# A cumulative complex product on Trainium2: a third plane holds minus the imaginary part, and each step ends in one addition of 96 elements in place of two of 48

## The chip, the cores and the metric

The program runs on one core of a Trainium2 chip. The metric is the device time of one execution in microseconds (us), from the median of the runs. Lower is better.

## The reference, cut to what matters

The first stage is a linear attention whose state decays by a complex factor. The two mixture and dense stages behind it are not touched.

```python
def _attn_ref(q, k, v, a_re, a_im):            # B, H, S, D = 4, 8, 768, 48
    mag = np.sqrt(a_re * a_re + a_im * a_im)
    scale = np.minimum(mag, 0.999) / (mag + 1e-06)
    a_re_n, a_im_n = (a_re * scale, a_im * scale)
    ...
    for t in range(S):
        ar, ai = (a_re_n[:, :, t, :, None], a_im_n[:, :, t, :, None])
        new_re = ar * S_re - ai * S_im
        new_im = ar * S_im + ai * S_re
        kv = np.einsum('bhd,bhe->bhde', k[:, :, t], v[:, :, t])
        S_re, S_im = (new_re + kv, new_im)
        y[:, :, t] = np.einsum('bhd,bhde->bhe', q[:, :, t], S_re)
    return y

def reference(**kwargs):
    x = attention rows, (3072, 384)
    x = _moe_ref(x=x, ...)      # 8 experts, 384 -> 1024 -> 384
    return _moe2_ref(x=x, ...)  # dense, 384 -> 2048 -> 384, leaky 0.01
```

## The kernel before, in words

**Two groups.** `attention` (line 42) cuts the 32 pairs of batch and head into GROUPS = 2 groups of 16, and the 768 steps into 8 chunks of CHUNK = 96. 16 x 8 = 128 pairs of head and chunk lie on the 128 partitions. Each group is one turn of a loop that every engine has (`Fori`), in two stages.

**Stage one: the cumulative product.** The decays of a chunk are multiplied up step by step, all 128 chunks at once. VectorE does it in NP = 8 pieces of PIECE = 12 steps each; `cumulate(s)` (line 385) is one piece. A step is a complex multiplication of 48 numbers: L400 multiplies the last cumulative value by the step's decay in all four combinations (192 elements), L405 subtracts two of the four products (48 elements, the real part) and L407 adds the other two (48 elements, the imaginary part; in the last step of a piece the same addition is L411). Each depends on the one before, so VectorE would stand in wait of its own pipeline. The code fills some of these places with work of other pieces, by hand: `beside(s, slot)` (line 373) is called behind L400 of step l with slot 2l, and behind L407 with slot 2l + 1. What stands in a slot:

- slot 0: `mag2(s + 1)`, L314, the squared magnitude of the next piece's decays
- slot 4: `norm(s - 1)`, L342
- slots 6, 8, 10, 12, 14: `scale_kq(s - 1, ...)`, L356 to L369
- slots 15, 17, 19, 21: `normalise(s + 1, 0 to 3)`: L321, L327, L330 and L334; the last one scales both planes of the next piece's decays in place (2 x 576 elements)

The decays lie in `A`, two planes (real, imaginary) for each of AB = 3 buffers, loaded by SyncE (L191).

**ScalarE beside it.** Its order is written out in the loop at L266: for each s `cum_squares(s - 1)` (L244), `norm_recip(s - 1)` (L250, L252), `roots(s + 1)` (L228 to L239, seven operations that give the scale), `copy_transposes(s - 2)` (L261, six copies out of PSUM) and `squares(s + 2)` (L221, the squares of both planes of a later piece, which `mag2` waits for). Ahead of the loop stand `squares(0)`, `roots(0)`, `squares(1)`.

**TensorE** transposes the scaled q and k of a finished piece (L498). **Stage two** is a loop over the 8 chunks (L510 for TensorE) with scores, states and outputs. Its two buffers are `AT` (scores, written by VectorE at L441) and `KB` (k by time, written by ScalarE at L287); both have memory of their own.

Every wait is on a named semaphore. Waits whose value hangs on the loop's turn need a register operation, which stands in the order of an engine as REGISTER_ALU.

Of the kernel before, what the change touches and what calls it, by code (L numbers as in the profile page):

```python
# [12 lines left out]
P = 128  # L13
# [22 lines left out]
QUAD = 4  # L36
# [5 lines left out]
def attention(nc, q, k, v, a_re, a_im, x_dram, decayed, mem, parts, psum, sem):  # L42
# [14 lines left out]
    vv = v.rearrange("b h (c t) e -> (b h) c t e", t=CHUNK)  # L57
    xv = x_dram.rearrange("(b c t) n -> c t b n", b=B, t=CHUNK)

    A = mem("a", 2 * AB * W).rearrange("p (c a w) -> p c a w", c=2, a=AB)  # L60
    Q, K = (mem(n, 2 * W).rearrange("p (a w) -> p a w", a=2) for n in ("q", "k"))
    cum = mem("cumulative", 2 * PIECE * D2).rearrange("p (a l c d) -> p a l c d", a=2, l=PIECE, c=2)
    qs = mem("q_scaled", 2 * PIECE * D2).rearrange("p (a l c d) -> p a l c d", a=2, l=PIECE, c=2)
    ks = mem("k_scaled", 2 * PIECE * D2).rearrange("p (a l c d) -> p a l c d", a=2, l=PIECE, c=2)
    temps = mem("elementwise", 10 * W)
    squared = temps[:, 0:2 * W].rearrange("p (c w) -> p c w", c=2)
    sqr, sqi, m2, r0, r2, e, u, n2, w0, z = (temps[:, i * W:(i + 1) * W] for i in range(10))
    csq = mem("cumulative_squares", PIECE * D2)
    product = mem("step_product", 2 * D2).rearrange("p (m c d) -> p m c d", m=2, c=2)
# [10 lines left out]
    grown, turned = (temps[:D2, i * NH * D:(i + 1) * NH * D].rearrange("p (h e) -> p h e", h=NH) for i in range(2))  # L80

    high, low, swap = parts
    AT = mem("scores_masked", NH * CHUNK)[:CHUNK].rearrange("p (u h t) -> p u h t", u=NQ, h=QUAD)
    KB = mem("k_by_time", NH * D2)[:CHUNK].rearrange("p (u h d) -> p u h d", u=NQ, h=QUAD)
    xo = mem("x_out", NH * D)[:CHUNK].rearrange("p (b n) -> p b n", b=BG)
    epsilon = mem("epsilon", 1)
    ones = mem("ones_column", 1)
# [20 lines left out]
    s_m2 = sem("mag2_ready")  # L108
    s_rs = sem("roots_ready")
    s_scale = sem("scale_ready")  # L110
    s_cum = sem("cumulative_ready")
    s_csq = sem("cumulative_squared")
    s_norm = sem("norm_ready")
# [24 lines left out]

    DVE_STEPS = NP * (6 + 2 * PIECE - 1) + 2 * (NC - 1)

    MAG2_SLOT, NORM_SLOT, SCALE_SLOTS, NORMALISE_SLOTS = 0, 4, (6, 8, 10, 12, 14), (15, 17, 19, 21)
    NORMALISE, SCALE = len(NORMALISE_SLOTS), len(SCALE_SLOTS)
    assert max(SCALE_SLOTS + NORMALISE_SLOTS) < 2 * PIECE - 1
    TR = 2 * NB * NP + 1
# [1 line left out]
    with nc.Block() as block:  # L148
# [35 lines left out]
        @block.sync  # L184
        def _(sp):
            with sp.Fori(0, GROUPS) as g:
                def load_a(s):

                    sp.wait_ge(s_cum, g * NP + max(s - AB + 1, 0) + START)
                    for c, src in enumerate((arv, aiv)):  # L190
                        sp.dma_start(A[:, c, s % AB], src[bass.ds(g * P, P), s * W:(s + 1) * W]).then_inc(s_aload[s % AB], 16)  # L191

                def load_kq(s):

                    sp.wait_ge(s_kq, g * NP + max(s - 1, 0) + START)
                    for tile, src in ((K, kv), (Q, qv)):
                        sp.dma_start(tile[:, s % 2], src[bass.ds(g * P, P), s * W:(s + 1) * W]).then_inc(s_kqload[s % 2], 16)

                for s in range(AB):
                    load_a(s)  # L200
                for s in range(NP):
                    load_kq(s)
                    if s + AB < NP:
                        load_a(s + AB)

        @block.scalar
        def _(act):
# [6 lines left out]
            with act.Fori(0, GROUPS) as g:  # L214
                steps = counter(g * 6 * NP)

                def squares(s):
                    act.wait_ge(s_aload[s % AB], g * len(range(s % AB, NP, AB)) * 32 + 32 * (s // AB + 1))

                    act.wait_ge(s_m2, g * NP + s + START)  # L220
                    nc.scalar.activation(squared, A[:, :, s % AB], ACT.Square).then_inc(s_asq, 1)  # L221

                def roots(s):

# [12 lines left out]
                    nc.scalar.activation(e, e, ACT.Exp, scale=-1.0).then_inc(s_act, 1)  # L237
                    act.wait_ge(s_act, steps(1))
                    nc.scalar.activation(e, e, ACT.Copy, scale=CAP * 1e-6, bias=-CAP).then_inc(s_rs, 1)  # L239

                def cum_squares(s):
                    act.wait_ge(s_cum, g * NP + s + 1 + START)
# [19 lines left out]

                squares(0)
                roots(0)
                squares(1)
                for s in range(NP + 2):  # L266

                    if 1 <= s <= NP:
                        cum_squares(s - 1)
                        norm_recip(s - 1)  # L270
                    if s + 1 < NP:
                        roots(s + 1)
                    if s >= 2:
                        copy_transposes(s - 2)
                    if s + 2 < NP:
                        squares(s + 2)
                n = 2 * NB * NP
# [28 lines left out]
        def _(dve):  # L306
            for n in (s_cum, s_kq, s_m2, s_scale, s_norm, s_mask):
                dve.sem_inc(n, START)
            with dve.Fori(0, GROUPS) as g:
# [6 lines left out]
                def normalise(s, n):  # L316
# [5 lines left out]
                    elif n < 3:  # L322

                        dve.wait_ge(s_dve, made["u"])
                        if n == 1:

                            nc.vector.scalar_tensor_tensor(u, u, -3.0, r0, ALU.add, ALU.mult).then_inc(s_dve, 1)  # L327
                        else:

                            nc.vector.scalar_tensor_tensor(u, u, -1.0 / CAP, e, ALU.max, ALU.mult).then_inc(s_scale, 1)  # L330
                            return
                    else:
                        dve.wait_ge(s_scale, g * NP + s + 1 + START)
                        nc.vector.tensor_tensor(A[:, :, s % AB], A[:, :, s % AB], u.unsqueeze(1).broadcast_to([P, 2, W]),  # L334
                                                ALU.mult).then_inc(s_dve, 1)
                    made["u"] = steps(1)

                def norm(s):
# [6 lines left out]
                def scale_kq(s, n):  # L345
# [3 lines left out]
                    if n == 0:  # L349
                        dve.wait_ge(s_kqload[s % 2], g * (NP // 2) * 32 + 32 * (s // 2 + 1))  # L350

                        if s >= 2:
                            dve.wait_ge(s_tr, g * TR + 2 * NB * (s - 1) + START)
                        else:
                            dve.wait_ge(s_tr, g * (TR - 1) + START)
                        nc.vector.tensor_tensor(qs[:, s % 2], cum[:, s % 2], qq, ALU.mult)  # L356
                        return
# [26 lines left out]

                def cumulate(s):

                    a = A[:, :, s % AB].rearrange("p c (l d) -> p c l d", d=D)
                    dve.wait_ge(s_dve, made["u"])
                    for l in range(PIECE):
                        now = cum[:, s % 2, l]  # L390
                        if s == 0 and l == 0:
                            nc.vector.tensor_copy(now, a[:, :, 0]).then_inc(s_dve, 1)
# [4 lines left out]
                        if l:  # L397
                            dve.wait_ge(s_dve, ready)

                        nc.vector.tensor_tensor(product, last.unsqueeze(1).broadcast_to([P, 2, 2, D]),  # L400
                                                a[:, :, l].unsqueeze(2).broadcast_to([P, 2, 2, D]), ALU.mult).then_inc(s_dve, 1)
                        ready = steps(1)
                        beside(s, 2 * l)
                        dve.wait_ge(s_dve, ready)
                        nc.vector.tensor_tensor(now[:, 0], product[:, 0, 0], product[:, 1, 1], ALU.subtract)  # L405
                        if l < PIECE - 1:
                            nc.vector.tensor_tensor(now[:, 1], product[:, 0, 1], product[:, 1, 0], ALU.add).then_inc(s_dve, 1)  # L407
                            ready = steps(1)
                            beside(s, 2 * l + 1)
                        else:  # L410
                            nc.vector.tensor_tensor(now[:, 1], product[:, 0, 1], product[:, 1, 0], ALU.add).then_inc(s_cum, 1)  # L411
# [1083 lines left out]
```

## Time and profile before

| | |
|---|---|
| median of 3 runs | 1203.02 us (1201.1 to 1206.52) |
| time of the profiled execution | 1203.06 us |
| its span, first to last instruction | 1201.5 us |
| TensorE busy | 903.8 us (75%) |
| VectorE busy | 580.8 us (48%) |
| ScalarE busy | 405.0 us (34%) |
| mean granted TensorE clock | 0.882 |

The page of the profile gives each engine's busy time as a share of the whole span. The span is a row of stages, so these shares say little of any one of them: the page's 40 slices and a table of busy time by stretch show which engine is full in which stage. "L400" is line 400 of the kernel before. DVE is VectorE, ACT is ScalarE, PE is TensorE. In the timeline each row is the start, the duration, the engine, the line, what is written and read with its shape, and in brackets the idle time ahead of it with what ended it. All buffers of the attention stage are pieces of one allocation with the name `attention`.

### The profile page before, as it was taken

The numbers are of one execution on the slowest core, as the hardware profiler recorded it, in microseconds if no ns is written. First come the engines' busy times: TensorE is split into PE (matmuls) and PEld (weight loads), VectorE is DVE, ScalarE is ACT, GpSimd is POOL, SyncE is SP. The second block draws the span as 40 slices with busy tenths as digits, with TensorE's granted clock in tenths as the row PEclk, the third lists the DMA queues.
The fourth block names the chain that finished last, engine by engine and source line by source line (L and its number), as shares of the span: only waits on it lengthen the run. The fifth ranks groups of instructions, "written<-read, shape, count | busy, mean of one in ns | idle before, by whom it ended". The sixth has DMA issues, their size and how long they took to land. (4 is left out here: it accounts for less than half of the span.)

```text
span 1201.5 us, 16961 instructions
## 1 busy us (share of the span) xinstructions
PE 903.8 (75%) x5689; PEld 764.2 (64%) x5690; DVE 580.8 (48%) x1317; ACT 405.0 (34%) x721; POOL 75.0 (6%) x111
## 2 busy tenths in 40 slices
PE   0222499951223699965789999759999999999998
PEld 0222399951223599932667777548888888888887
DVE  6999935539999645505122121233333343333333
ACT  4566532334765423221012111213222323233222
POOL 1000000000000000000110010150101010000000
PEclk9766599985566799977799999969999999999999
DMA  4121211211221012164575544150110102000000
GB/s 112 66 79 60 79 41 48 53 43 40 79 79 40 1 41 53 39 209 169 198 275 172 206 145 131 39 156 2 35 44 27 53 13 67 1 27 1 27 1 27
DMA packets 45165, 89.47 MB, mean 74 GB/s; under 512 B 4288, under 2 KB 28096, under 8 KB 44704
## 3 DMA queue, kind: packets, MB, share of 16 engines
q1 hardware_dynamic: 35232, 67.66, 16.3%
q0 software_dynamic: 4224, 12.98, 4.2%
q10 hardware_dynamic: 5632, 7.87, 2.1%
q8 instruction: 41, 0.67, 0.2%
q14 instruction: 36, 0.29, 0.1%
HBM read 72.76 MB, written 15.73 MB: 74 GB/s over the span
## 5 line engine op out<-in xcount | busy, mean ns | idle before, releaser
L498 PE MATMUL bank<-attention 128*96 128x128 f32 x384 | 84.7, 415 | 225.2 <-ACT attention L261 136.8
L498 PEld LDWEIGHTS bank<-attention 128*96 128x96 f32 x384 | 73.4, 197 | 235.8 <-ACT attention L261 146.4
L1371 PE MATMUL bank<-dense_xT,w_in_split 128*128 128x512 f32 x864 | 214.5, 393 | 1.4 <-DVE dense_xT L1281 1.4
L1382 PE MATMUL bank<-dense_hT,w_out_split 128*128 128x512 f32 x864 | 211.6, 389 | 0.0
L1300 DVE TENSOR_TENSOR leaky<-low,bank 128x512 f32<-128x512 f32 x96 | 66.0, 688 | 248.1 <-ACT low L1335 248.1
L1371 PEld LDWEIGHTS bank<-dense_xT,w_in_split 128*128 128x128 f32 x864 | 162.1, 189 | 35.2 <-DVE dense_xT L1281 1.8
L1382 PEld LDWEIGHTS bank<-dense_hT,w_out_split 128*128 128x128 f32 x864 | 162.0, 188 | 34.5 <-DVE dense_hT L1303 0.8
L1335 ACT ACTIVATE low<-bank 128x512 f32<-128x512 f32 x96 | 57.4, 598 | 276.1 <-PE bank L1371 276.1
L549 PE MATMUL bank<-attention 96*96 96x96 f32 x512 | 85.9, 249 | 0.2
L551 PE MATMUL bank<-attention 96*96 96x96 f32 x512 | 85.2, 248 | 0.0
L1181 DVE TENSOR_SCALAR expert_hT<-bank 128x128 f32<-128x128 f32 x64 | 18.6, 291 | 118.5 <-PE bank L1123 118.2
L400 DVE TENSOR_TENSOR attention<-attention 128x192 f32<-128x192 f32 x190 | 67.7, 356 | 5.8
L1123 PEld LDWEIGHTS bank<-expert_xT,w_even 128*128 128x128 f32 x384 | 53.0, 202 | 22.6 <-issue 9.9
L1303 DVE TENSOR_TENSOR dense_hT<-leaky,dense_hT 128x512 fp32r<-128x512 f32 x96 | 65.7, 685 | 0.1
L1123 PEld LDWEIGHTS bank<-expert_xT,w_odd 128*128 128x128 f32 x384 | 50.1, 191 | 22.4 <-issue 10.8
L549 PEld LDWEIGHTS bank<-attention 96*96 96x96 f32 x512 | 64.0, 165 | 0.5 <-issue 0.5
L551 PEld LDWEIGHTS bank<-attention 96*96 96x96 f32 x512 | 64.0, 165 | 0.0
L1123 PE MATMUL bank<-expert_xT,w_even 128*128 128x128 f32 x384 | 54.0, 287 | 8.3 <-issue 7.2
L1150 ACT ACTIVATE expert_hT<-bank 128x128 f32<-128x128 f32 x64 | 17.8, 278 | 122.8 <-PE bank L1123 122.5
L1344 ACT CAST dense_hT<-leaky 128x512 fp32r<-128x512 f32 x96 | 58.8, 612 | 0.2 <-DVE leaky L1300 0.2
L1123 PE MATMUL bank<-expert_xT,w_odd 128*128 128x128 f32 x384 | 51.0, 276 | 8.3 <-issue 8.3
L517 PE MATMUL bank<-attention 96*96 96x96 f32 x512 | 54.9, 250 | 2.9 <-ACT attention L279 1.7
(173 smaller groups left out, 1228.8 us busy)
## 6 DMA issues: line engine op xcount, KB each, us to landing
w_even<-in_moe_w SPq DMA_DIRECT2D x8, 1536.0 KB, 10.1
w_odd<-in_moe_w SPq DMA_DIRECT2D x8, 1536.0 KB, 9.3
attention<-in_a_re SPq DMA_DIRECT2D x16, 288.0 KB, 2.9
attention<-in_a_im SPq DMA_DIRECT2D x16, 288.0 KB, 3.2
attention<-in_v POOLq DMA_DIRECT2D x16, 288.0 KB, 4.8
attention<-in_k SPq DMA_DIRECT2D x16, 288.0 KB, 3.6
attention<-in_q SPq DMA_DIRECT2D x16, 288.0 KB, 3.9
x_rows<-attention ACTq DMA_DIRECT2D x16, 288.0 KB, 2.6
```

What stands on the lines that cost most here:

```text
L400: nc.vector.tensor_tensor(product, last.unsqueeze(1).broadcast_to([P, 2, 2, D]), a[:, :, l].unsqueeze(2).broadcast_to([P, 2, 2, D]), ALU.m ...
L498: ins = nc.tensor.transpose(psT[n % 4][:D2, i * P:(i + 1) * P], tile[:, (j % NB) * TPB + i].rearrange("p c d -> p (c d)"), ident)
L517: ins = nc.tensor.matmul(psA[j % 2][:, i], KT[:, j * QUAD + i, t], QT[:, j * QUAD + i, t], start=True, stop=True)
L549: nc.tensor.matmul(psY_wide[j][:, i:i + 2], AT[:, h // QUAD, h % QUAD], V_wide[:, t % 2, h:h + 2], start=True, stop=False)
L551: ins = nc.tensor.matmul(psY_wide[j][:, i:i + 2], QT[:, h, t], state_wide[:, h:h + 2], start=False, stop=True)
L1123: ins = nc.tensor.matmul(psH[f % 4], W1[half][:, k, f * P:(f + 1) * P], xT[:, k], start=(k == 0), stop=(k == KD - 1))
L1300: nc.vector.tensor_tensor(act_h[:, g % 3], low[:, g % 3], psH[g % 3], ALU.max).then_inc(s_act, 1)
L1303: nc.vector.tensor_tensor(hT[:, (g - 1) % HR, 1], act_h[:, (g - 1) % 3], hT[:, (g - 1) % HR, 0].bitcast(F32), ALU.subtract).then_inc(s_hl, 1)
L1335: nc.scalar.mul(low[:, g % 3], psH[g % 3], 0.01).then_inc(s_low, 1)
L1344: nc.scalar.copy(hT[:, (g - 1) % HR, 0], act_h[:, (g - 1) % 3]).then_inc(s_hh, 1)
L1371: ins = nc.tensor.matmul(psH[g % 3], W_in[:, a, k, f * P:(f + 1) * P], xT[:, n % 2, b, k], start=(k == 0 and (a, b) == SPLIT[0]), stop=(k ...
L1382: ins = nc.tensor.matmul(psO[m], W_out[:, a, f, m * P:(m + 1) * P], hT[:, g % HR, b], start=(f == 0 and (a, b) == SPLIT[0]), stop=(f == KF ...
```

## The change

`A` gets a third plane. Its planes are now 0: minus the imaginary part, 1: real, 2: imaginary. The loads, the squares and the normalisation work on planes 1 and 2; a new ScalarE operation, `minus_imaginary(s)`, writes plane 0 from the normalised plane 2. The multiplication of a step reads the decays as (re, im) for the last real part and as (-im, re) for the last imaginary part, by a pattern that steps one plane back for its outer index and one plane on for its inner one. Both components then come out as one sum, and the two operations of 48 elements become one addition of 96. `cumulate(s)` waits at its start for `minus_imaginary(s)` (semaphore `minus_imaginary_ready`), and `minus_imaginary(s)` for the normalisation of piece s (`a_normalised`). The normalisation moves from slots 15, 17, 19, 21 to 15, 16, 17, 19. `AT` and `KB` now lie in the memory of the scaled q and k, with one wait more for the first pieces of a group (`s_y`).

```diff
-    A = mem("a", 2 * AB * W).rearrange("p (c a w) -> p c a w", c=2, a=AB)
+    A = mem("a", 3 * AB * W).rearrange("p (a c w) -> p a c w", c=3, a=AB)
...
+    q_place, k_place = (t.rearrange("p a l c d -> p (a l c d)")[:CHUNK] for t in (qs, ks))
...
-    AT = mem("scores_masked", NH * CHUNK)[:CHUNK].rearrange("p (u h t) -> p u h t", u=NQ, h=QUAD)
-    KB = mem("k_by_time", NH * D2)[:CHUNK].rearrange("p (u h d) -> p u h d", u=NQ, h=QUAD)
+    AT = q_place[:, 0:NH * CHUNK].rearrange("p (u h t) -> p u h t", u=NQ, h=QUAD)
+    KB = k_place[:, 0:NH * D2].rearrange("p (u h d) -> p u h d", u=NQ, h=QUAD)
...
-    MAG2_SLOT, NORM_SLOT, SCALE_SLOTS, NORMALISE_SLOTS = 0, 4, (6, 8, 10, 12, 14), (15, 17, 19, 21)
+    MAG2_SLOT, NORM_SLOT, SCALE_SLOTS, NORMALISE_SLOTS = 0, 4, (6, 8, 10, 12, 14), (15, 16, 17, 19)
...
+                def minus_imaginary(s):
+                    act.wait_ge(s_an, g * NP + s + 1)
+                    nc.scalar.mul(A[:, s % AB, 0], A[:, s % AB, 2], -1.0).then_inc(s_mi, 1)
...
                 squares(0)
                 roots(0)
+                minus_imaginary(0)
                 squares(1)
                 for s in range(NP + 2):
...
                     if s >= 2:
                         copy_transposes(s - 2)
+                    if s + 1 < NP:
+                        minus_imaginary(s + 1)
                     if s + 2 < NP:
                         squares(s + 2)
...
                         dve.wait_ge(s_scale, g * NP + s + 1 + START)
-                        nc.vector.tensor_tensor(A[:, :, s % AB], A[:, :, s % AB], u.unsqueeze(1).broadcast_to([P, 2, W]),
-                                                ALU.mult).then_inc(s_dve, 1)
+                        nc.vector.tensor_tensor(A[:, s % AB, 1:3], A[:, s % AB, 1:3], u.unsqueeze(1).broadcast_to([P, 2, W]),
+                                                ALU.mult).then_inc(s_an, 1)
...
+                            dve.wait_ge(s_y, g * 2 * NC + START)
                             dve.wait_ge(s_tr, g * (TR - 1) + START)
...
-                    dve.wait_ge(s_dve, made["u"])
+                    dve.wait_ge(s_mi, g * NP + s + 1)
...
-                        nc.vector.tensor_tensor(product, last.unsqueeze(1).broadcast_to([P, 2, 2, D]),
-                                                a[:, :, l].unsqueeze(2).broadcast_to([P, 2, 2, D]), ALU.mult).then_inc(s_dve, 1)
+                        turns = bass.AP(tensor=at.tensor, offset=at.offset, ap=[at.ap[0], [-W, 2], [W, 2], at.ap[-1]])
+                        nc.vector.tensor_tensor(product, last.unsqueeze(2).broadcast_to([P, 2, 2, D]), turns,
+                                                ALU.mult).then_inc(s_dve, 1)
...
-                        nc.vector.tensor_tensor(now[:, 0], product[:, 0, 0], product[:, 1, 1], ALU.subtract)
                         if l < PIECE - 1:
-                            nc.vector.tensor_tensor(now[:, 1], product[:, 0, 1], product[:, 1, 0], ALU.add).then_inc(s_dve, 1)
+                            nc.vector.tensor_tensor(now, product[:, 0], product[:, 1], ALU.add).then_inc(s_dve, 1)
```

The order of two engines, at the places where it moves. Line numbers behind the change are some 5 to 15 higher. First VectorE at the start of a group. Before (L334 normalises piece 0, L392 copies its first step, L314 is `mag2(1)`, then the steps):

```order
L334 TENSOR_TENSOR attention<-attention 128x2x576 [waits scale_ready]
L388 REGISTER_ALU
L392 COPY attention<-attention 128x96 [waits attention_dve_step]
L314 SCALAR_TENSOR_TENSOR attention<-attention 128x576 [waits a_squared]
L398 REGISTER_ALU
L400 TENSOR_TENSOR attention<-attention 128x192 [waits attention_dve_step]
L404 REGISTER_ALU
L405 TENSOR_TENSOR attention<-attention 128x48 [waits attention_dve_step]
L407 TENSOR_TENSOR attention<-attention 128x48
```

The same place with the change:

```order
L346 TENSOR_TENSOR attention<-attention 128x1152 [waits scale_ready]
L406 COPY attention<-attention 128x96 [waits minus_imaginary_ready]
L326 SCALAR_TENSOR_TENSOR attention<-attention 128x576 [waits a_squared]
L412 REGISTER_ALU
L415 TENSOR_TENSOR attention<-attention 128x192 [waits attention_dve_step]
L419 REGISTER_ALU
L421 TENSOR_TENSOR attention<-attention 128x96 [waits attention_dve_step]
```

The copy now waits for ScalarE, and a step has two operations in place of three. Next, VectorE at the border of two pieces. Before (L334 in slot 21, then step 11 and the first step of the next piece):

```order
L334 TENSOR_TENSOR attention<-attention 128x2x576 [waits scale_ready]
L398 REGISTER_ALU
L400 TENSOR_TENSOR attention<-attention 128x192 [waits attention_dve_step]
L404 REGISTER_ALU
L405 TENSOR_TENSOR attention<-attention 128x48 [waits attention_dve_step]
L411 TENSOR_TENSOR attention<-attention 128x48
L388 REGISTER_ALU [waits cumulative_ready]
L400 TENSOR_TENSOR attention<-attention 128x192 [waits attention_dve_step]
L314 SCALAR_TENSOR_TENSOR attention<-attention 128x576 [waits a_squared]
```

With the change (L346 in slot 19, then steps 10 and 11, then the next piece):

```order
L346 TENSOR_TENSOR attention<-attention 128x1152 [waits scale_ready]
L412 REGISTER_ALU
L415 TENSOR_TENSOR attention<-attention 128x192 [waits attention_dve_step]
L419 REGISTER_ALU
L421 TENSOR_TENSOR attention<-attention 128x96 [waits attention_dve_step]
L412 REGISTER_ALU
L415 TENSOR_TENSOR attention<-attention 128x192 [waits attention_dve_step]
L419 REGISTER_ALU
L425 TENSOR_TENSOR attention<-attention 128x96 [waits attention_dve_step]
L415 TENSOR_TENSOR attention<-attention 128x192 [waits minus_imaginary_ready,cumulative_ready]
L326 SCALAR_TENSOR_TENSOR attention<-attention 128x576 [waits a_squared]
```

Two steps lie behind the normalisation in place of one, and the register operation that waited for `cumulative_ready` is gone: the multiplication carries both waits itself. Last, ScalarE between the roots of piece 1 (L239) and the squares of the cumulative product (L244). Before:

```order
L237 ACTIVATE attention<-attention 128x576 [waits attention_act_step]
L238 REGISTER_ALU
L239 ACTIVATE attention<-attention 128x576 [waits attention_act_step]
L218 ISA
L221 ACTIVATE attention<-attention 128x1152 [waits mag2_ready,a_loaded_2]
L244 ACTIVATE attention<-attention 128x1152 [waits norm_ready,cumulative_ready]
```

With the change:

```order
L242 ACTIVATE attention<-attention 128x576 [waits attention_act_step]
L243 REGISTER_ALU
L244 ACTIVATE attention<-attention 128x576 [waits attention_act_step]
L248 ACTIVATE attention<-attention 128x576 [waits a_normalised]
L223 ISA
L226 ACTIVATE attention<-attention 128x1152 [waits mag2_ready,a_loaded_2]
L253 ACTIVATE attention<-attention 128x1152 [waits norm_ready,cumulative_ready]
```

The squares of a later piece (L221, now L226) stand behind the new operation L248, which waits for VectorE.

## Rows read from the trace of the kernel before

**Rows 1.** The page: busy time of each engine over the span.
```profile
PE 903.8 (75%) x5689; PEld 764.2 (64%) x5690; DVE 580.8 (48%) x1317; ACT 405.0 (34%) x721; POOL 75.0 (6%) x111
```

**Rows 2.** Busy time by stretch: stage one and two of group 0, stage one of group 1.
```profile
core 0: us, PE busy (x) PEld busy (x) DVE busy (x) ACT busy (x) POOL busy (x), PEclk, DMA share, GB/s
15.55:150.28 134.73, 38.03 (x169) 32.55 (x170) 128.73 (x372) 78.67 (x121) 0.00 (x0) 0.68 0.20 66
150.28:262.00 111.72, 105.44 (x1158) 103.49 (x1158) 50.06 (x89) 32.00 (x66) 7.82 (x8) 0.97 0.19 50
272.29:407.00 134.71, 36.80 (x169) 31.91 (x170) 128.72 (x372) 78.56 (x121) 0.00 (x0) 0.59 0.16 53
```

**Rows 3.** Waits: TensorE for the last scaling of k, in all of attention.
```profile
PE bank L498 <- DVE attention L369: 88.4, 6, 38.6
```

**Rows 4.** Groups by line: multiplication and subtraction of a step; busy us, mean ns.
```profile
L400 DVE TENSOR_TENSOR attention<-attention 128x192 f32<-128x192 f32 x190 | 67.7, 356 | 5.8
L405 DVE TENSOR_TENSOR attention<-attention 128x48 f32<-128x48 f32 x190 | 38.9, 205 | 3.2
```

**Rows 5.** Timeline, VectorE: end of piece 0's normalisation, then the first steps.
```profile
14.16 1.36 DVE L334 TENSOR_TENSOR attention<-attention 128x1152 f32<-128x1152 f32 x1
15.55 0.21 DVE L392 COPY attention<-attention 128x96 f32<-128x96 f32 x1
15.68 0.75 DVE L314 SCALAR_TENSOR_TENSOR attention<-attention 128x576 f32<-128x576 f32 x1
16.34 0.35 DVE L400 TENSOR_TENSOR attention<-attention 128x192 f32<-128x192 f32 x1
16.73 0.21 DVE L405 TENSOR_TENSOR attention<-attention 128x48 f32<-128x48 f32 x1
16.86 0.20 DVE L407 TENSOR_TENSOR attention<-attention 128x48 f32<-128x48 f32 x1
17.09 0.36 DVE L400 TENSOR_TENSOR attention<-attention 128x192 f32<-128x192 f32 x1
```

**Rows 6.** Timeline, VectorE: piece 0, step 7's addition and slot 15 behind it.
```profile
21.38 0.20 DVE L407 TENSOR_TENSOR attention<-attention 128x48 f32<-128x48 f32 x1
21.50 0.75 DVE L321 TENSOR_TENSOR attention<-attention 128x576 f32<-128x576 f32 x1
```

**Rows 7.** Timeline, VectorE: border of pieces 0 and 1, and the start of piece 2.
```profile
25.40 1.35 DVE L334 TENSOR_TENSOR attention<-attention 128x1152 f32<-128x1152 f32 x1
26.67 0.35 DVE L400 TENSOR_TENSOR attention<-attention 128x192 f32<-128x192 f32 x1
...
27.18 0.20 DVE L411 TENSOR_TENSOR attention<-attention 128x48 f32<-128x48 f32 x1
27.50 0.36 DVE L400 TENSOR_TENSOR attention<-attention 128x192 f32<-128x192 f32 x1
27.78 0.75 DVE L314 SCALAR_TENSOR_TENSOR attention<-attention 128x576 f32<-128x576 f32 x1
...
44.44 0.36 DVE L400 TENSOR_TENSOR attention<-attention 128x192 f32<-128x192 f32 x1
```

**Rows 8.** Timeline, ScalarE: roots and squares of pieces 0 to 2, and the squares of 4.
```profile
8.41 0.67 ACT L231 ACTIVATE attention<-attention 128x576 f32<-128x576 f32 x1
8.98 0.67 ACT L233 ACTIVATE attention<-attention 128x576 f32<-128x576 f32 x1
9.56 0.76 ACT L235 ACTIVATE attention<-attention 128x576 f32<-128x576 f32 x1
...
11.65 1.15 ACT L221 ACTIVATE attention<-attention 128x1152 f32<-128x1152 f32 x1
16.46 0.68 ACT L228 ACTIVATE attention<-attention 128x576 f32<-128x576 f32 x1 [3.67 <-DVE attention L314]
...
20.42 0.68 ACT L239 ACTIVATE attention<-attention 128x576 f32<-128x576 f32 x1
...
56.47 1.16 ACT L221 ACTIVATE attention<-attention 128x1152 f32<-128x1152 f32 x1
```

More of the change, by code:

```diff
@@ L68, in attention @@
     csq = mem("cumulative_squares", PIECE * D2)
-    product = mem("step_product", 2 * D2).rearrange("p (m c d) -> p m c d", m=2, c=2)
+    product = mem("step_product", 2 * D2).rearrange("p (k c d) -> p k c d", k=2, c=2)
     QT = mem("q_transposed", NH * S)[:D2].rearrange("p (h c l) -> p h c l", h=NH, c=NC)
@@ L110, in attention @@
     s_scale = sem("scale_ready")
+    s_an = sem("a_normalised")
+    s_mi = sem("minus_imaginary_ready")
     s_cum = sem("cumulative_ready")
@@ L137, in attention @@
     s_count = sem("under_smallest_counted")
-    DVE_STEPS = NP * (6 + 2 * PIECE - 1) + 2 * (NC - 1)
-    MAG2_SLOT, NORM_SLOT, SCALE_SLOTS, NORMALISE_SLOTS = 0, 4, (6, 8, 10, 12, 14), (15, 17, 19, 21)
+    DVE_STEPS = NP * (5 + 2 * PIECE - 1) + 2 * (NC - 1)
+    MAG2_SLOT, NORM_SLOT, SCALE_SLOTS, NORMALISE_SLOTS = 0, 4, (6, 8, 10, 12, 14), (15, 16, 17, 19)
     NORMALISE, SCALE = len(NORMALISE_SLOTS), len(SCALE_SLOTS)
@@ L190, in load_a @@
                     for c, src in enumerate((arv, aiv)):
-                        sp.dma_start(A[:, c, s % AB], src[bass.ds(g * P, P), s * W:(s + 1) * W]).then_inc(s_aload[s % AB], 16)
+                        sp.dma_start(A[:, s % AB, 1 + c], src[bass.ds(g * P, P), s * W:(s + 1) * W]).then_inc(s_aload[s % AB], 16)
                 def load_kq(s):
@@ L220, in squares @@
                     act.wait_ge(s_m2, g * NP + s + START)
-                    nc.scalar.activation(squared, A[:, :, s % AB], ACT.Square).then_inc(s_asq, 1)
+                    nc.scalar.activation(squared, A[:, s % AB, 1:3], ACT.Square).then_inc(s_asq, 1)
                 def roots(s):
@@ L333, in normalise @@
                         dve.wait_ge(s_scale, g * NP + s + 1 + START)
-                        nc.vector.tensor_tensor(A[:, :, s % AB], A[:, :, s % AB], u.unsqueeze(1).broadcast_to([P, 2, W]),
-                                                ALU.mult).then_inc(s_dve, 1)
+                        nc.vector.tensor_tensor(A[:, s % AB, 1:3], A[:, s % AB, 1:3], u.unsqueeze(1).broadcast_to([P, 2, W]),
+                                                ALU.mult).then_inc(s_an, 1)
+                        return
                     made["u"] = steps(1)
@@ L385, in cumulate @@
                 def cumulate(s):
-                    a = A[:, :, s % AB].rearrange("p c (l d) -> p c l d", d=D)
-                    dve.wait_ge(s_dve, made["u"])
+                    dve.wait_ge(s_mi, g * NP + s + 1)
                     for l in range(PIECE):
                         now = cum[:, s % 2, l]
+                        at = A[:, s % AB, 1, l * D:(l + 1) * D]
                         if s == 0 and l == 0:
-                            nc.vector.tensor_copy(now, a[:, :, 0]).then_inc(s_dve, 1)
+                            nc.vector.tensor_copy(now, A[:, s % AB, 1:3, 0:D]).then_inc(s_dve, 1)
                             ready = steps(1)
@@ L410, in cumulate @@
                         else:
-                            nc.vector.tensor_tensor(now[:, 1], product[:, 0, 1], product[:, 1, 0], ALU.add).then_inc(s_cum, 1)
+                            nc.vector.tensor_tensor(now, product[:, 0], product[:, 1], ALU.add).then_inc(s_cum, 1)
                             dve.wait_ge(s_cum, g * NP + s + 1 + START)
```

## The prediction

> **What bounds the kernel now.** I read the page first [rows 1]. TensorE is busy 75% of the span and VectorE 48%, which would say that VectorE is not worth an edit. But the span is a row of stages, so the table by stretch comes next [rows 2]. In stage one of either group VectorE is busy 128.7 of 134.7 us while TensorE works 38 and ScalarE 79; in stage two TensorE is busy 105 of 112. So VectorE sets stage one and TensorE stage two, and the table of waits has TensorE standing 88 us for VectorE's last scaling of k [rows 3]. The granted TensorE clock was 0.68 in stage one of group 0 and 0.59 in that of group 1, and both lasted 134.7 us: that stage does not follow TensorE's clock. What VectorE saves in stage one moves all that is behind it by as much, twice.
>
> Then the timeline inside a step [rows 5]. The multiplication starts at 16.34, the subtraction at 16.73 (0.39 later), the addition at 16.86 (0.13), the next multiplication at 17.09 (0.23). The first and the last gap are dependences: the next operation starts 0.03 to 0.04 after its input is complete. The middle one is not. It is what one operation of 48 elements costs when it follows another that it does not need.
>
> **The change part by part.**
>
> *One addition for two operations.* 192 elements last 0.356 us and 48 last 0.205 [rows 4]: 1.05 ns an element, so 48 more elements cost 0.05 and an addition of 96 should last 0.255. The second operation follows the first by 0.13 [rows 5], and the work in a slot follows an addition by 0.12 [rows 6]: 0.125, of which 0.05 is elements and 0.075 a fixed part. The change keeps the elements and drops one fixed part. This holds in a bare step and in one with work in a slot, since that work stands ahead of or behind the same pair. 190 steps x 0.075 = **14.25 us** gained. From below the price is zero saved elements and 0.060 fixed (what 0.66 from the start of L314 to the next operation leaves over 576 elements of 1.05 ns) [rows 5]; from above 0.125, if 96 elements took no longer than 48. I take 0.075, as the row of this very pair shows it.
>
> On the size of that fixed part the Trainium skill has a rule, in "VectorE: DVE Perf Modes", section on the TRN2 errata: an operation from SBUF to SBUF takes 58 cycles plus its elements at 0.96 GHz, 60 ns of fixed cost. By it 11.4 us would be gained in place of 14.25.
>
> *The multiplication's new pattern.* Still 192 elements from runs of 48, now with one step back. Before, the same operation had both inputs with repeated runs and planes far apart, and L334, which goes through two planes and repeats its second input, took 1.35 for 1152 elements [rows 7], 1.05 ns each over the fixed part. I take zero; the upper bound is 0.100, the second half (96 elements) at half rate.
>
> *The border of two pieces.* From L411 to the next multiplication 0.32 passes [rows 7], where a bare step has 0.23 [rows 5]. The order shows why: a register operation waited there for `cumulative_ready`, and it is gone; the multiplication now carries that wait and the new one. 7 borders x 2 groups x 0.09 = **1.26 us** gained.
>
> *The start of a group.* New wait, on the path. L334 ends at 15.52 [rows 5]. ScalarE starts 0.03 after its input (L314 ends at 16.43, L228 starts at 16.46) [rows 8]; `minus_imaginary` is 576 elements, as L231, so 0.67 long, and the next independent operation starts 0.57 after it (8.41 to 8.98) [rows 8]. So it runs 15.55 to 16.22 and the copy L392 waits till 16.25 though it reads no minus plane. Worse is what is queued behind it on ScalarE: `squares(1)`, which was run at 11.65, far ahead of use [rows 8], now runs 16.12 to 17.27, and `mag2(1)` starts at 17.30, not 15.68. 1.62 x 2 = **3.24 us** lost. Then `roots(1)`, which follows `mag2(1)`: it ended at 21.10 for a use at 21.50 [rows 6, 8], 0.37 of slack after the handover. Seven steps of 0.075 stand between the two on VectorE: 0.52 - 0.37 = 0.16 of wait, x 2 = **0.3 us** lost.
>
> *The same queue in every later piece.* `squares(s + 2)` ran in the middle of a piece (56.47, for a use behind 61) [rows 8]; now it stands behind `minus_imaginary(s + 1)`, which waits for slot 19. With T the start of that normalisation: it ends at T + 1.35, `minus_imaginary` runs from T + 1.38 to 2.05, `squares` from T + 1.95 to 3.10, and `mag2` can start at T + 3.13. VectorE meanwhile reaches step 10 at T + 1.27 [rows 7], its addition at 1.66, step 11 at 1.94, its addition at 2.33, the next piece at 2.61 and slot 0 at 2.89 (0.28 after a multiplication) [rows 7]. It waits 0.24. That is so for pieces 1 to 6: 12 x 0.24 = **2.9 us** lost. The moved normalisation slots cost nothing themselves, as the same four operations stand between the same kind of neighbours; they buy the one step of cover that holds this wait down. Without that step (0.67) the wait would be 0.91.
>
> *Covered.* `minus_imaginary` is done at T + 2.05, 0.56 ahead of the piece that needs it. `cum_squares` starts up to 0.5 later than before, behind `squares`: T + 3.02 to 4.2, for slot 4 at T + 5.0. ScalarE has 56 us free in stage one [rows 2]; the 16 new operations take 11. SyncE's loads wait for VectorE's pieces and lie three buffers ahead. The new wait on `s_y` is met: ScalarE's first work in group 1 stands behind its copies of the last outputs, and VectorE behind that. `AT` and `KB` are written behind TensorE's transposes in any case.
>
> **Sum:** 14.25 + 1.26 - 3.24 - 0.3 - 2.9 = 9.1 us. The profiled execution took 1203.06 us (its span 1201.5), the median is 1203.02: nothing to correct. Forecast **1194.0 us**, span 1192.4.
>
> **The rivals.**
>
> *A smaller fixed part.* 0.060 a step in place of 0.075, for which the 0.66 behind L314 speaks [rows 5] and against which the pair itself does. Gained 11.4 + 1.26, lost 3.24 + 0.1 + 12 x 0.21: 6.8, so 1196.3. The Trainium skill's figure in "VectorE: DVE Perf Modes" (the errata section) is this case.
>
> *A longer leg on ScalarE.* If `minus_imaginary` takes 0.76 as L235 does [rows 8], and `squares` starts only behind its end (0.79 in place of 0.57), 14 waits grow by 0.22: 3.1 more lost, 1197.1. L235 is a logarithm with a bias, L231 is nearer, which speaks against.
>
> *An addition whose 96 elements cost no more than 48.* 23.75 + 1.26 - 3.24 - 1.0 - 12 x 0.34 = 16.7: 1186.4. The copy of 96 elements took 0.21 [rows 5], which speaks for it; it has one input, though, and the two-input rows keep their slope.
>
> *The other side: the pattern that steps back.* If VectorE streams the second half of the multiplication at half rate, each of 190 costs 0.100 more. The wait at slot 0 and that for the roots vanish, and the sum is 14.25 + 1.26 - 19.0 - 3.24 = -6.7: slower, 1209.8. It decides from 0.06 us an operation on, where gain and loss meet. No row before has a step back; all rows with other jumps show the full rate, against it.
>
> The Trainium skill, "Vector Engine (DVE) Microarchitecture Reference", on the SBUF access granule, says that hops are free between runs of two adjacent words or more. Rows of L334 agree so far as they go (1.05 ns an element) [rows 7].
>
> **How the numbers follow.** A measurement of this kernel tells a change from none at about 0.5%, 6 us: faster means below 1197.0. Chances: forecast 0.65, smaller fixed part 0.12, longer ScalarE leg 0.12, free addition 0.05, slow pattern 0.06. The runs shown lie from 1.9 below to 3.5 above their median; that spread puts 0.07 of the forecast, 0.03 of the first rival and 0.08 of the second above 1197.0. Faster: 0.58 + 0.09 + 0.04 + 0.05 = 0.76; slower 0.06; the rest 0.18. The range goes from 1190.0 (the forecast, its spread, and some way to the free addition) to 1199.5 (the second rival and most of its spread), and leaves out the free addition, the slow pattern and the tails, under 0.2 together.
>
> **What would show it.** In the changed kernel's profile: an addition of 96 elements x190 at 0.255 us; multiplications still at 0.356; next to no idle before these. A piece that took 16.94 (27.50 to 44.44) [rows 7] takes 16.94 - 0.90 - 0.09 + 0.24 = 16.19. Idle of 0.24 before each `mag2` from piece 1 on, released by ScalarE's squares, and 0.7 + 0.9 around the copy at a group's start. Stage two as long as before. It is wrong if multiplications are longer (pattern), if the step is 0.70 or more long, if the wait at slot 0 is over half a microsecond, or if stage two grows by what stage one loses.

## The result and the profile after

| | before | with the change |
|---|---|---|
| median | 1203.51 us (1201.1 to 1206.52, 5 runs) | 1196.53 us (1195.68 to 1197.36, 5 runs) |
| profiled execution, its span | 1203.06 us, 1201.5 us | 1196.53 us, 1195.0 us |

The ratio is 0.9942, with a 95% interval of 0.9924 to 0.9959: 7.0 us faster, 4.9 to 9.1. Forecast were 1194.0 us, 9.1 less, in a range of 1190.0 to 1199.5.

The profile after, in the order of the rows ahead. First the page's busy times:

```profile
PE 899.6 (75%) x5689; PEld 761.3 (64%) x5690; DVE 569.1 (48%) x1127; ACT 414.5 (35%) x737; POOL 74.9 (6%) x111
```

Against [rows 1] VectorE has 190 instructions and 11.7 us less, ScalarE 16 more and 9.5 us more. The groups by line (busy us, mean ns, idle time before them and what ended it):

```profile
L415 DVE TENSOR_TENSOR attention<-attention 128x192 f32<-128x192 f32 x190 | 67.6, 356 | 5.0
L421 DVE TENSOR_TENSOR attention<-attention 128x96 f32<-128x96 f32 x174 | 44.0, 253 | 2.2
L326 DVE SCALAR_TENSOR_TENSOR attention<-attention 128x576 f32<-128x576 f32 x16 | 12.1, 758 | 20.6 <-ACT attention L226 20.6
```

The multiplication takes 356 ns as before [rows 4]: its step back costs nothing. The addition takes 253 (258 in the last step of a piece, where it is L425). `mag2` (L326) waits for ScalarE's squares. The start of group 0 on VectorE, as in [rows 5]:

```profile
14.20 1.36 DVE L346 TENSOR_TENSOR attention<-attention 128x1152 f32<-128x1152 f32 x1
16.31 0.21 DVE L406 COPY attention<-attention 128x96 f32<-128x96 f32 x1 [0.75 <-ACT attention L248]
17.36 0.76 DVE L326 SCALAR_TENSOR_TENSOR attention<-attention 128x576 f32<-128x576 f32 x1 [0.84 <-ACT attention L226]
18.04 0.35 DVE L415 TENSOR_TENSOR attention<-attention 128x192 f32<-128x192 f32 x1
18.42 0.26 DVE L421 TENSOR_TENSOR attention<-attention 128x96 f32<-128x96 f32 x1
18.72 0.36 DVE L415 TENSOR_TENSOR attention<-attention 128x192 f32<-128x192 f32 x1
```

and ScalarE beside it, as in [rows 8]:

```profile
11.11 0.68 ACT L244 ACTIVATE attention<-attention 128x576 f32<-128x576 f32 x1
15.60 0.68 ACT L248 ACTIVATE attention<-attention 128x576 f32<-128x576 f32 x1 [3.80 <-DVE attention L346]
16.18 1.15 ACT L226 ACTIVATE attention<-attention 128x1152 f32<-128x1152 f32 x1
...
22.11 0.68 ACT L244 ACTIVATE attention<-attention 128x576 f32<-128x576 f32 x1
27.56 0.68 ACT L248 ACTIVATE attention<-attention 128x576 f32<-128x576 f32 x1 [4.77 <-DVE attention L346]
28.15 1.15 ACT L226 ACTIVATE attention<-attention 128x1152 f32<-128x1152 f32 x1
29.21 1.15 ACT L253 ACTIVATE attention<-attention 128x1152 f32<-128x1152 f32 x1
```

ScalarE has been idle for 3.80 us when the new operation starts at 15.60, and only then do the squares run that used to run at 11.65. The copy starts at 16.31 and `mag2` at 17.36: 1.64 late, taking off the 0.04 by which this trace runs behind the other. The border of pieces 0 and 1, as in [rows 6, 7]:

```profile
22.53 0.26 DVE L421 TENSOR_TENSOR attention<-attention 128x96 f32<-128x96 f32 x1
22.83 0.76 DVE L333 TENSOR_TENSOR attention<-attention 128x576 f32<-128x576 f32 x1
...
25.66 0.26 DVE L421 TENSOR_TENSOR attention<-attention 128x96 f32<-128x96 f32 x1
26.17 1.36 DVE L346 TENSOR_TENSOR attention<-attention 128x1152 f32<-128x1152 f32 x1 [0.26 <-issue]
27.45 0.35 DVE L415 TENSOR_TENSOR attention<-attention 128x192 f32<-128x192 f32 x1
...
28.52 0.26 DVE L425 TENSOR_TENSOR attention<-attention 128x96 f32<-128x96 f32 x1
28.81 0.36 DVE L415 TENSOR_TENSOR attention<-attention 128x192 f32<-128x192 f32 x1
29.33 0.76 DVE L326 SCALAR_TENSOR_TENSOR attention<-attention 128x576 f32<-128x576 f32 x1 [0.16 <-ACT attention L226]
```

Four things are read here. L333, which needs the last of the roots, starts 0.30 behind the addition where 0.17 is usual; the roots end at 22.79 (L244 above). The border has shrunk from 0.32 to 0.29 though the addition is longer: about 0.09 has gone, together with the register operation that stood there. `mag2` starts 0.52 behind the multiplication in place of 0.28, a wait of 0.24 as forecast. The page shows only 0.16 of it as idle, since the multiplication is still running for the first part. And L346 starts 0.51 behind the addition where 0.17 is usual: 0.34 that nothing in the profile explains ("issue").

**Where the time went.** The length of stage one can be read to 0.05 us: from the start of the first normalisation of a group (L334, L346) to the start of the clearing of the state behind it (the memset L433, L447). In the kernel before: 14.16 to 150.28. With the change it ends at 146.51. The two rows, before first:

```profile
150.28 0.70 DVE L433 MEMSET attention<- 96x768 f32 x1
...
146.51 0.70 DVE L447 MEMSET attention<- 96x768 f32 x1
```

That is 132.31 in place of 136.12, and the same to 0.05 in group 1: 3.8 us saved in each, 7.6 in all. From there on, stage two kept its length to within 0.2 us (from that memset to the first load of x in the routing stage: 112.25 and 112.40), and routing, experts and the dense stage took 682.2 us in one profile and 683.2 in the other. -7.6 + 0.1 + 1.0 = -6.5, the difference of the spans. The stages behind attention are not touched by any kernel here, and they took between 681.2 and 686.2 us in the ten profiles. So the experiments below are judged by stage one, in a table, as well as by their ratios. Inside stage one a piece of twelve steps, 16.94 before and forecast at 16.19, now takes 16.26 (16.34 in piece 1).

### The profile page after: what moved, and what is told of

It is laid out like the page before. It is cut to its first block and busy times, and to the rows that moved or that the text cites. A ratio compares the mean times of both kernels' runs of the same rounds, so it can differ in the third digit from the quotient of the medians.

```text
span 1195.0 us, 16785 instructions
## 1 busy us (share of the span) xinstructions
PE 899.6 (75%) x5689; PEld 761.3 (64%) x5690; DVE 569.1 (48%) x1127; ACT 414.5 (35%) x737; POOL 74.9 (6%) x111
## 5 line engine op out<-in xcount | busy, mean ns | idle before, releaser
L512 PE MATMUL bank<-attention 128*96 128x128 f32 x384 | 81.9, 405 | 220.7 <-ACT attention L270 131.9
L415 DVE TENSOR_TENSOR attention<-attention 128x192 f32<-128x192 f32 x190 | 67.6, 356 | 5.0
```

Of the source, the lines that this page charges most:

```text
L415: nc.vector.tensor_tensor(product, last.unsqueeze(2).broadcast_to([P, 2, 2, D]), turns, ALU.mult).then_inc(s_dve, 1)
L512: ins = nc.tensor.transpose(psT[n % 4][:D2, i * P:(i + 1) * P], tile[:, (j % NB) * TPB + i].rearrange("p c d -> p (c d)"), ident)
```

## The experiments

All times in us; ratios are to the kernel before, with 95% intervals. "Stage one" is the length defined above, in group 0; group 1 agreed to 0.06 in every kernel.

| kernel | stage one | ratio | median |
|---|---|---|---|
| before | 136.12 | | 1203.5 to 1204.6 |
| the change | 132.31 | 0.9942 (0.9924 to 0.9959) | 1196.53 |
| e1_squares_first | 129.88 | 0.9885 (0.9870 to 0.9900) | 1191.19 |
| e2_copy_free | 129.18 | 0.9869 (0.9854 to 0.9884) | 1189.16 |
| e3_old_slots | 136.36 | 0.9999 (0.9989 to 1.0008) | 1204.65 |
| e4_two_additions | 137.89 | 1.0021 (1.0012 to 1.0030) | 1207.13 |
| e5_buffers_only | 136.42 | 1.0005 (0.9996 to 1.0014) | 1204.54 |
| e6_slot_18 | 130.47 | 0.9909 (0.9894 to 0.9923) | 1193.33 |
| e7_copy_free_slot_18 | 128.83 | 0.9886 (0.9871 to 0.9900) | 1190.22 |
| e8_double_minus | 131.57 | 0.9929 (0.9916 to 0.9942) | 1196.15 |

### e1_squares_first: is it the queue on ScalarE?

```diff
-                minus_imaginary(0)
                 squares(1)
+                minus_imaginary(0)
...
-                    if s + 1 < NP:
-                        minus_imaginary(s + 1)
                     if s + 2 < NP:
                         squares(s + 2)
+                    if s + 1 < NP:
+                        minus_imaginary(s + 1)
```

> The change with ScalarE's order turned at two places: squares(1) ahead of minus_imaginary(0), and squares(s + 2) ahead of minus_imaginary(s + 1). Theory (the squares are late only because they are queued behind an operation that waits for VectorE): the 0.245 us from multiplication to mag2 beyond its usual 0.28 goes in 12 pieces (2.9 us), and mag2(1) starts 0.13 behind the copy in place of 1.05 (2 x 0.92 = 1.8 us); multiplications do not wait for minus_imaginary, which is done 0.5 ahead. 4.8 us less than the change: about 1191.7, idle ahead of mag2 none from piece 1 on. Rival (the handover from VectorE to ScalarE and back is what costs, whatever the order): the wait moves to the first multiplication of a piece and the time stays at 1196.5.

VectorE's timeline of this kernel:

```profile
16.31 0.21 DVE L406 COPY attention<-attention 128x96 f32<-128x96 f32 x1 [0.75 <-ACT attention L248]
16.44 0.75 DVE L326 SCALAR_TENSOR_TENSOR attention<-attention 128x576 f32<-128x576 f32 x1
...
27.88 0.36 DVE L415 TENSOR_TENSOR attention<-attention 128x192 f32<-128x192 f32 x1
28.16 0.75 DVE L326 SCALAR_TENSOR_TENSOR attention<-attention 128x576 f32<-128x576 f32 x1
```

Both waits of `mag2` are gone (0.13 behind the copy, 0.28 behind the multiplication), and none came in their place. Stage one is 2.43 shorter than with the change, 4.9 in two groups, against 4.8 expected. The handover from engine to engine was not the cost; the order behind it was.

### e2_copy_free: the rest of a group's start

The edit is made in the kernel of e1.

```diff
-                    dve.wait_ge(s_mi, g * NP + s + 1)
+                    dve.wait_ge(s_mi if s else s_an, g * NP + s + 1)
...
                             beside(s, 0)
+                            dve.wait_ge(s_mi, g * NP + s + 1)
                             continue
```

> The same, and the copy that opens a group waits for the normalisation alone; the wait for minus_imaginary stands behind the copy and mag2(1), ahead of the first multiplication. Theory: the minus plane is complete at about 16.3 and the first multiplication comes at about 16.4, so nothing of a group's start is left on the path: 0.72 x 2 = 1.4 us less than with the squares first, about 1190.3. Rival: roots(1) is due at slot 15 and comes no earlier in relation to it; the saving is given back there; a wait of over 0.4 at slot 15 and 1191.7.

```profile
15.55 0.21 DVE L406 COPY attention<-attention 128x96 f32<-128x96 f32 x1
15.68 0.75 DVE L326 SCALAR_TENSOR_TENSOR attention<-attention 128x576 f32<-128x576 f32 x1
16.35 0.36 DVE L416 TENSOR_TENSOR attention<-attention 128x192 f32<-128x192 f32 x1
```

Stage one lost another 0.70, twice 0.7 = 1.4 us as expected; the copy started at 15.55, as in the kernel before, and the first multiplication without a wait. This is the fastest kernel by its median, 1189.16, with e7 next to it: 1.3% under the kernel before.

### e3_old_slots: are the moved slots what keeps the wait small?

```diff
-    MAG2_SLOT, NORM_SLOT, SCALE_SLOTS, NORMALISE_SLOTS = 0, 4, (6, 8, 10, 12, 14), (15, 16, 17, 19)
+    MAG2_SLOT, NORM_SLOT, SCALE_SLOTS, NORMALISE_SLOTS = 0, 4, (6, 8, 10, 12, 14), (15, 17, 19, 21)
```

> The change with the normalisation left in slots 15, 17, 19, 21. Theory: one step of cover less. The normalisation that minus_imaginary waits for starts 0.68 nearer to the end of the piece, so the wait at mag2 is 0.9 in place of 0.245 (12 x 0.67 = 8.0 us), and the first multiplication of a piece waits 0.1 to 0.15 for the minus plane: about 1204.8, no better than the kernel before. Rival (the wait is covered by other things, the slots do not matter): 1196.5.

```profile
28.12 0.26 DVE L425 TENSOR_TENSOR attention<-attention 128x96 f32<-128x96 f32 x1
28.64 0.36 DVE L415 TENSOR_TENSOR attention<-attention 128x192 f32<-128x192 f32 x1 [0.27 <-ACT attention L248]
29.62 0.76 DVE L326 SCALAR_TENSOR_TENSOR attention<-attention 128x576 f32<-128x576 f32 x1 [0.62 <-ACT attention L226]
```

The multiplication now comes 0.52 behind the addition (0.29 without a wait) and `mag2` 0.98 behind the multiplication (0.28): 0.93 of waits a piece in place of 0.24. The split was expected otherwise: 0.9 at `mag2` and 0.10 to 0.15 at the multiplication, where 0.70 and 0.23 were found. Stage one grew by 4.05, 8.1 in two groups, as 6 x 0.70 + 7 x 0.23 - 6 x 0.24 - 0.34 has it; the last term is the gap ahead of L346, which is not there in this kernel. The whole gain of the change was gone (ratio 0.9999). So the one addition pays only as long as the new wait has cover.

### e4_two_additions: the waits without the gain

```diff
-                            nc.vector.tensor_tensor(now, product[:, 0], product[:, 1], ALU.add).then_inc(s_dve, 1)
+                            nc.vector.tensor_tensor(now[:, 0], product[:, 0, 0], product[:, 1, 0], ALU.add)
+                            nc.vector.tensor_tensor(now[:, 1], product[:, 0, 1], product[:, 1, 1], ALU.add).then_inc(s_dve, 1)
...
-                            nc.vector.tensor_tensor(now, product[:, 0], product[:, 1], ALU.add).then_inc(s_cum, 1)
+                            nc.vector.tensor_tensor(now[:, 0], product[:, 0, 0], product[:, 1, 0], ALU.add)
+                            nc.vector.tensor_tensor(now[:, 1], product[:, 0, 1], product[:, 1, 1], ALU.add).then_inc(s_cum, 1)
```

> The change with all its waits and its third plane, but each step ends in two additions of 48 elements. Theory: the one addition is worth 0.07 us in each of 190 steps, 13.3 us; the waits at mag2 shrink by two steps' worth each (12 x 0.14) and the one for the roots goes (0.3): 11.3 us more than the change, about 1207.8, slower than the kernel before by 4, which is the price of the waits alone. Rival (the gain comes from elsewhere, as the new places of the buffers or the register operations dropped): near 1196.5.

```profile
18.05 0.35 DVE L415 TENSOR_TENSOR attention<-attention 128x192 f32<-128x192 f32 x1
18.44 0.21 DVE L421 TENSOR_TENSOR attention<-attention 128x48 f32<-128x48 f32 x1
18.56 0.20 DVE L422 TENSOR_TENSOR attention<-attention 128x48 f32<-128x48 f32 x1
18.80 0.36 DVE L415 TENSOR_TENSOR attention<-attention 128x192 f32<-128x192 f32 x1
...
28.89 0.20 DVE L427 TENSOR_TENSOR attention<-attention 128x48 f32<-128x48 f32 x1
29.12 0.36 DVE L415 TENSOR_TENSOR attention<-attention 128x192 f32<-128x192 f32 x1
```

A bare step is 0.75 again, with the change 0.68 (18.04 to 18.72). Stage one is 5.58 longer than with the change, 11.2 in two groups, against 11.3 expected, and 1.77 longer than before. So the new waits cost 3.5 us more than the shorter borders give back; the wait at `mag2` is 0.10 a piece here, since the two steps that cover it are 0.07 longer each. The last two rows are a border: 0.23, as in a bare step, where the kernel before has 0.32 between the same two operations. So the border's 0.09 does not come from the one addition. It went where the register operation went, but no run puts that operation back alone.

The starts in the timelines of stage one in group 0 give the step's size better than single rows. From one operation of 48 to the next: 0.121 on the mean of 95 places in the kernel before (0.122 in this one). From an addition to the next multiplication: 0.236 behind 48 elements (73 places here), 0.288 behind 96 (73 places with the change). 0.121 + 0.236 - 0.288 = 0.069, and 0.070 where a slot follows the addition (0.121 + 0.119 - 0.170).

### e5_buffers_only: the other part of the change alone

```diff
+    q_place, k_place = (t.rearrange("p a l c d -> p (a l c d)")[:CHUNK] for t in (qs, ks))
...
-    AT = mem("scores_masked", NH * CHUNK)[:CHUNK].rearrange("p (u h t) -> p u h t", u=NQ, h=QUAD)
-    KB = mem("k_by_time", NH * D2)[:CHUNK].rearrange("p (u h d) -> p u h d", u=NQ, h=QUAD)
+    AT = q_place[:, 0:NH * CHUNK].rearrange("p (u h t) -> p u h t", u=NQ, h=QUAD)
+    KB = k_place[:, 0:NH * D2].rearrange("p (u h d) -> p u h d", u=NQ, h=QUAD)
...
+                            dve.wait_ge(s_y, g * 2 * NC + START)
                             dve.wait_ge(s_tr, g * (TR - 1) + START)
```

> The kernel before with only AT and KB placed in the memory of the scaled q and k, and the wait on the outputs that comes with it. Theory: nothing, the wait is met long before and the place does not matter: within 0.1% of the kernel before, stages one and two of the same length. Rival: the new place or the wait costs or gains; then stage two or the first pieces of group 1 change by over 0.3 us.

Nothing that the runs can tell from zero. The trace tells a little more than expected: stage one is 0.30 longer. Of that, 0.08 comes at the first scaling of q, where the wait was added, in group 0 too, where nothing can be waited for; 0.17 is one gap of 0.45 behind a multiplication, where 0.28 is usual:

```profile
104.47 0.36 DVE L402 TENSOR_TENSOR attention<-attention 128x192 f32<-128x192 f32 x1
104.92 1.36 DVE L371 TENSOR_TENSOR attention<-attention 128x1152 f32<-128x1152 f32 x1
```

The same place had 0.28 in the kernel before. Such a gap stood in piece 7 there, ahead of L356, and stands in piece 0 with the change, ahead of L346. They come and go also where the edit did not touch their place.

### e6_slot_18: the cover by one number

```diff
-    MAG2_SLOT, NORM_SLOT, SCALE_SLOTS, NORMALISE_SLOTS = 0, 4, (6, 8, 10, 12, 14), (15, 16, 17, 19)
+    MAG2_SLOT, NORM_SLOT, SCALE_SLOTS, NORMALISE_SLOTS = 0, 4, (6, 8, 10, 12, 14), (15, 16, 17, 18)
```

> The change with one number moved: the last normalisation in slot 18 (behind the multiplication of step 9) in place of 19 (behind its addition); ScalarE's order as in the change. Theory: what counts is the distance from the start T of that normalisation to slot 0 of the next piece. It grows by one addition, 0.29, to T + 3.20, while the squares are done at T + 3.15: the 0.245 at mag2 goes, 12 times, 2.9 us less than the change, a ratio to before of about 0.992. Rival (the wait belongs to the handovers and not to the distance): the ratio stays at 0.994.

```profile
25.47 1.35 DVE L346 TENSOR_TENSOR attention<-attention 128x1152 f32<-128x1152 f32 x1
...
28.40 0.36 DVE L415 TENSOR_TENSOR attention<-attention 128x192 f32<-128x192 f32 x1
28.67 0.75 DVE L326 SCALAR_TENSOR_TENSOR attention<-attention 128x576 f32<-128x576 f32 x1
```

`mag2` starts at T + 3.20 with no wait, as worked out. Stage one is 1.84 shorter than with the change in group 0 and 1.79 in group 1, 3.6 us in all: 2.9 for the waits, and 0.6 because the gap ahead of L346 (0.34 and 0.29) went as well.

### e7_copy_free_slot_18: the same number where no wait is left

The edit is that of e6, made in the kernel of e2.

> The kernel of e2 with the last normalisation in slot 18. Theory: no wait of the squares is left there, so the number does nothing for it: as e2, ratio 0.987. The unexplained idle of 0.25 ahead of that normalisation in piece 0 may or may not go with its place: at most 0.5 us.

Stage one is 0.35 shorter than in e2, near the size of the gap ahead of L346, which went here too. The ratios of e2 and e7 overlap: which of the two is faster is not settled by the runs.

### e8_double_minus: how much cover is left

The edit is made in the kernel of e2.

```diff
-                steps = counter(g * 6 * NP)
+                steps = counter(g * 7 * NP)
...
-                    nc.scalar.mul(A[:, s % AB, 0], A[:, s % AB, 2], -1.0).then_inc(s_mi, 1)
+                    nc.scalar.mul(A[:, s % AB, 0], A[:, s % AB, 2], -1.0).then_inc(s_act, 1)
+                    act.wait_ge(s_act, steps(1))
+                    nc.scalar.mul(A[:, s % AB, 0], A[:, s % AB, 2], -1.0).then_inc(s_mi, 1)
```

> The kernel of e2 in which minus_imaginary is done twice, the second waiting for the first (0.71 us more on ScalarE, 16 times, 11 us in all). Theory: in e2 it is done at T + 2.06 for a multiplication at T + 2.64, 0.55 of cover; now it is done at T + 2.77 and each piece waits 0.15, each group's start 0.6: 14 x 0.15 + 2 x 0.6 = 3.3 us more than e2, ratio 0.9895; 0.71 x 16 = 11.4 us would be more if it were on the path throughout. Rival: ScalarE has so much free time that nothing shows, ratio 0.987.

ScalarE, then VectorE:

```profile
26.37 0.68 ACT L248 ACTIVATE attention<-attention 128x576 f32<-128x576 f32 x1 [3.94 <-DVE attention L348]
27.09 0.68 ACT L250 ACTIVATE attention<-attention 128x576 f32<-128x576 f32 x1
```

```profile
27.33 0.26 DVE L428 TENSOR_TENSOR attention<-attention 128x96 f32<-128x96 f32 x1
27.88 0.36 DVE L418 TENSOR_TENSOR attention<-attention 128x192 f32<-128x192 f32 x1 [0.29 <-ACT attention L250]
```

The direction is right and the size too small. The multiplication waits 0.26 (0.55 behind the addition, less 0.29), not 0.15, and stage one is 2.39 longer than in e2, 4.8 us in two groups in place of 3.3. Whole times are coarser: the medians of e2 and e8 lie 7.0 apart, the spans of their profiles 3.6. The second operation ends at 27.77 and the multiplication starts 0.11 later; I had counted 0.03 or less for that handover. In e3 the same pair of operations has 0.11 too, while the copy L406 and `mag2` follow their ScalarE operation by 0.03. 11.4 us of new work on ScalarE cost 4.8 in stage one: the rest had cover.

## Why the prediction held, and where it was off

The measured 1196.53 us lies in the range; the mechanism held and one term was too large. The total alone would not have shown that: it lies next to the 1196.3 of the rival with the smaller fixed part. That closeness is luck: stage one gained 7.6 us where that rival adds up to 6.8, and the rest of the span, which the change does not touch, took 1.0 us more in this profile. What decides between the two is the spacing of the operations.

- **VectorE sets stage one, and what is saved there moves the rest.** Held. Stage two kept its length to 0.2 us; 7.6 us saved in stage one came out as 6.5 in the span, the missing 1.0 being in stages that vary by more than that from profile to profile.
- **One fixed part less a step: 14.25 us.** Right in kind, too large. 0.075 was read from two rows of 0.13 and 0.12; the mean over 95 places is 0.121, and the step gains 0.069 to 0.070: 13.2 us. This is the largest miss, 1.0 us. The rival with 0.060 is out, though 0.0695 lies between the two. Its price was one row too, L314's 0.66 (less 576 x 1.05 ns that leaves 0.055; 0.060 comes with 1.04 ns). Over many rows of the kernel before both readings meet: L321, L327 and L330 are followed by a multiplication after 0.669 on the mean of 21 places, L334 with twice the elements after 1.269 on the mean of 7, so 576 elements take 0.600, one takes 1.04 ns, and the fixed part is 0.069; the pair of 48 gives 0.121 - 0.050 = 0.071. The Trainium skill, "VectorE: DVE Perf Modes", section on the TRN2 errata, has 58 cycles, 60 ns, which is lower than the 0.071 of the pair. The Trainium skill, "Vector Engine (DVE) Microarchitecture Reference", on measured stream behaviour, has about 75 ns per instruction after queue overlap, and the trace's 71 ns is nearer to that.
- **The pattern with a step back costs nothing.** Held: 356 ns before and after. That rival, the only one that ended slower, is out.
- **Border of two pieces: 1.26 us.** Held in size: 0.32 became 0.29 with an addition 0.05 longer, and 0.23 in e4 with the additions of before. That the register operation was the cause is argued from the order of the instructions, not shown.
- **Start of a group: 3.24 lost.** Held: 1.64 twice, and e1 and e2 took it back in two parts, 0.92 and 0.70 a group.
- **Roots: 0.3 lost.** Held: L333 started 0.30 behind the addition where 0.17 is usual, 0.13 in place of 0.16, and in e4, with the two additions, the wait went as expected.
- **Queue in later pieces: 2.9 lost.** Held: 0.24 each. Turning ScalarE's order round (e1) and the normalisation one slot earlier (e6) took it away, and the normalisation two slots later (e3) made it 0.93 a piece, where the prediction has 0.91. In e3 0.23 of that stood at the multiplication and not at `mag2`.
- **Covered work.** Held. `minus_imaginary` did not hold up a later piece, and e8 found the end of that cover: 0.58 between its end at T + 2.06 and the multiplication, less the longer handover. `cum_squares` started later (at 29.21, 0.43 behind the addition L425 that it reads), and L355, the first to need it, still came 0.27 behind the multiplication as everywhere. The wait on `s_y` cost 0.08 in a group at most (e5).
- **Not foreseen.** The gap ahead of L346 in piece 0, 0.34 in group 0 and 0.29 in group 1 (0.6 us), against which the gap of 0.25 in piece 7 went away. Net 0.3 us lost.

In group 0: 95 x 0.0695 (steps) + 7 x 0.09 (borders) - 1.64 (start) - 0.13 (roots) - 6 x 0.24 (`mag2`) - 0.34 (gap ahead of L346) + 0.18 = 3.9, where 3.81 was measured. The last term is what the gaps elsewhere gave back, 0.25 in piece 7 less 0.07 at the first scaling of q. What ends such a gap stays open: the table of waits shows one ("issue") for VectorE in stage one of seven kernels and none in e3, e6 and e7, and no experiment was aimed at it.

## What to carry to other kernels

A new operation on an engine with free time need cost nothing there and can still cost on the path: what counts is what is queued behind it while it waits for its input, and how long before its result is needed that input comes. Put it behind work that is ready. And when two small operations become one, the gain is the gap between their starts less the elements kept, here 0.07 us of a 0.2 us operation; take it as a mean over many places, since two rows read to 0.01 us gave 0.075 here, and one row 0.060.

## What the runs showed of the hardware

- The multiplication, which waits on two semaphores at a border, started 0.11 us behind the ScalarE operation that released it, in e3 (L415) and e8 (L418); the copy L406 and `mag2` started 0.03 behind theirs. Why is not shown.
- VectorE operations of 48 elements last 0.21 where their input has just come and 0.20 right behind another; an addition of 96 behind a wait lasts 0.26, and 0.25 in a full queue.
- Gaps of 0.17 to 0.34 us in VectorE's stream that no semaphore ends, at the same place in both groups of a kernel: about 0.26 ahead of the first scaling in piece 7 (before, e4, e5), 0.34 in group 0 and 0.29 in group 1 ahead of L346 (L348 in e8) in piece 0 (the change, e1, e2, e8), 0.17 ahead of L371 (e5). In e3, e6 and e7 there is none.
